# A copy of outputs behind the signs, and the last batch's restacks from two queues

## The chip, the cores and the metric

The kernel runs on one core of one Trainium2 chip. The metric is the device time of one execution in microseconds. Before the change it is 613.03 us, the median of three runs (612.97 to 613.81).

A core has four compute engines with programs of their own: TensorE (PE, with its weight loads as PEld), VectorE (DVE), ScalarE (ACT) and GpSimd (POOL). SyncE (SP) only issues transfers. A row with SPq or ACTq is the issue of a DMA by SyncE or by ScalarE; the transfers themselves run on 16 DMA engines. Engines wait for one another by semaphores.

## The reference

Inputs are q, k, v and complex decays a for 4 batches, 8 heads, 768 times and 48 channels, and the weights of two feed-forward parts.

```python
mag = np.sqrt(a_re * a_re + a_im * a_im)
scale = np.minimum(mag, 0.999) / (mag + 1e-06)
for t in range(S):                       # a linear recurrence with complex decays
    new_re = ar * S_re - ai * S_im
    new_im = ar * S_im + ai * S_re
    S_re, S_im = new_re + k[t] v[t]^T, new_im
    y[t] = q[t] @ S_re
x = y as (3072, 384)
d = exp(x @ phi), normalised over the tokens          # soft mixture of 8 experts, 4 slots each
slot_out[e] = relu(slot_input[e] @ w1[e]) @ w2[e]     # 8 x (384 x 1024 and 1024 x 384)
x = softmax(x @ phi) @ slot_out
out = relu(x @ w_in) ** 2 @ w_out                     # 384 x 2048 and 2048 x 384
```

## The kernel before

The recurrence is worked in chunks of 128 times: 6 per batch, 24 in all, numbered n from 0. Within a chunk the decays are turned into running products, so that the chunk becomes ordinary matrix products: scores of keys and queries (L1180), masked; outputs (L1220, L1223); and the state that goes on to the next chunk (L1198, L1201). Batches and stages count from 0 too.

The program is written by hand for each engine, as one list of instructions in a fixed order; there is no scheduler. Each engine's loop runs over stages p from 0 to 4 and places c from 0 to 5. In stage p VectorE makes the decay products of batch p, while all engines work on chunk n = 6 (p - 1) + c of the batch before. Stage 2 therefore runs chunks 6 to 11, stage 3 chunks 12 to 17, stage 4 chunks 18 to 23 with no products left to make. Behind it come the experts (355 to 392 us), whose weights are 25 MB, and the last part (392 to the end).

For each chunk, in this order:

- VectorE multiplies keys and queries by their products into `xout` (`key_query`, L934, twice, with `weigh`, L916, between them), writes the chunk's turn of the state (`build_turn`, L946) and later masks the scores in two halves (`apply_mask`, L955), the second of which waits for the second key copy.
- `stack(n)` copies `xout` by six DMAs of 128 KB into `stk` (L276): three for the part c = 0 and three for c = 1. The scores wait for all six (the semaphore `stacked`). The product of chunk n + 2 waits for them too.
- TensorE runs the scores of n, then the outputs of n - 1, the next state, the turn of the outputs (L1259) and their logits (L1242). Between them stand filler matmuls (L1166); in stage 4 nearly none, but 20 ahead of the scores of chunk 18.
- ScalarE copies the transposed keys out of PSUM in two halves (`copy_kt`, L471), the outputs (`copy_y`, L487), the state (L477), the turned outputs (L503) and the raw logits (`copy_raw`, L494).

At place 4 of a stage ScalarE squares the products (`product_squares`, L430, two of 1728 columns and two of 576), which VectorE sums (L873). At place 5 ScalarE takes logs (L436) and an exponential (L449) and then, in stages 0 to 2, makes the sign planes of the next batch: three operations for each of three planes (`signs`, L461, L462, L464). VectorE's first product of a batch (L822) waits for all nine. The four small rows L905 to L908 write the turn factors `gd`, which `stack_turns` restacks into `gst` by six DMAs (L286); `build_turn` of the next batch's first chunk waits for these.

ScalarE's queue also loads expert weights, as half matrices of 768 KB (`load_half`, L371) or quarters (`load_part`, L377); a half is issued at the head of each place of stage 3. The SyncE queue loads the other matrices (L291) once it has issued the last restack.

Of the kernel before, what the change touches and what calls it, by code (L numbers as in the profile page):

```python
# [16 lines left out]
B, H, S, D = 4, 8, 768, 48  # L17
CH = 128
# [24 lines left out]
def program(nc, a_all, xq_all, v_all, phi, w1, w2, w_in, w_out, out):  # L43
    with ExitStack() as ctx:
# [187 lines left out]
        def has_turn(n):  # L232
            return n % NC < NC - 1
# [18 lines left out]
        def _(sp):  # L252
# [16 lines left out]
            def stack(n):  # L269
                sp.wait_ge(kq_ready, 2 * (n + 1))  # L270
                if n >= NST:
                    sp.wait_ge(y_done, n - NST + 1)
                for c in range(2):
                    for t in range(DT):
                        k = c * R1 + t
                        sp.dma_start(stk[k:k + DT * (DL - 1) + 1:DT, n % NST, :, 0:2 * CH], xout[:, n % NOUT, c, t])\  # L276
                          .then_inc(stacked[n % NST], 16)

            def stack_turns(b):
                sp.wait_ge(chain, C_ALL * (b + 1))  # L280
                if b:
                    sp.wait_ge(rot_ready, (NC - 1) * b)
                for c in range(2):
                    for t in range(DT):
                        k = c * R1 + t
                        sp.dma_start(gst[k:k + DT * (DL - 1) + 1:DT],  # L286
                                     gd[:, c, t].rearrange("p c g -> p (c g)")).then_inc(g_stacked, 16)
# [77 lines left out]
        def _(act):  # L365

            def load_half(i):

                k, half = EARLY[i // 2], slice(i % 2 * KM * FE // 2, (i % 2 + 1) * KM * FE // 2)
                src = (w2 if k % 2 else w1)[k // 2].rearrange("p a b -> p (a b)")  # L370
                act.dma_start(wt[k][:, half], src[:, half]).then_inc(ld_w[k], 16)  # L371

            def load_part(k, i, j):

                part = slice(i * KM * FE // 4, j * KM * FE // 4)
                src = (w2 if k % 2 else w1)[k // 2].rearrange("p a b -> p (a b)")
                act.dma_start(wt[k][:, part], src[:, part]).then_inc(ld_w[k], 16)  # L377

            def take_squares(b, t):
                act.wait_ge(ld_raw[t], 16 * (b + 1))  # L380
# [177 lines left out]
            for p in range(B + 1):  # L558
                for c in range(NC + 2 * (p == B)):
# [7 lines left out]
                    if p == B - 1:  # L567
                        if c == 0:
                            act.wait_ge(an_ready, DT * B)
                        load_half(c)  # L570
                    if prepares:
                        if c < 2:
                            take_squares(p + 1, c)
# [14 lines left out]
                        copy_kt(n, 0)  # L588
                    if pair is not None:
                        copy_flipped(2 * pair)  # L590
                    if p < B and late:
                        product_squares(p, 0, 1)
                    if 0 <= n < NT and has_turn(n):
                        copy_kt(n, 1)
                    if p == B and c < NC:
                        if c == 0:
                            act.wait_ge(chain, C_ALL * B)
                            act.wait_ge(kq_ready, 2 * NC * (B - 1))
                            load_part(6, 3, 4)
                        if c >= 2:  # L600
                            load_half(NC + c)

                    if p == B and c == 1:
                        load_part(10, 0, 2)
# [16 lines left out]
                    if c == NC - 1 and prepares:  # L621
                        log_sums(p, 0)
                        log_sums(p, 1)
                        table()
                        exponential(p, 0, 1)
                    if 1 <= n < NT:
                        copy_y(n - 1)
                    if c == NC - 1 and prepares:
                        signs(p + 1)
                    if c == NC - 1 and p < B:  # L630
                        exponential(p, 1, NC - 1)
                    if pair is not None:
# [915 lines left out]
```

## Time and profile before

| | |
|---|---|
| median of the runs | 613.03 us |
| the profiled execution | 619.11 us |
| its span | 617.4 us |
| TensorE busy | 523.8 us (85%) |
| VectorE busy | 393.0 us (64%) |
| ScalarE busy | 336.5 us (55%) |
| stages 1 to 4 | 60 to 355 us |
| experts | 355 to 392 us |
| last part | 392 to 617 us |

The profile is taken on one execution, which lasted 6.1 us longer than the median of the others. The shares of busy time are means over stages that have different limits; what a wait costs is read in its stage. In a row, the number in brackets with an arrow is the time for which the engine stood idle ahead of it, and what ended that. The granted clock is TensorE's, as a share of 2.4 GHz.

### The profile page before, as it was taken

To read this page: it belongs to the slowest core of one execution; us is meant where nothing else is said; L and a number is where in the kernel's file an instruction comes from. 1 tells how busy PE (TensorE), PEld (TensorE's weight loads), DVE (VectorE), ACT (ScalarE), POOL (GpSimd) and SP (SyncE) were. 2 spreads that over 40 slices of the span, in tenths; PEclk is the share of its full clock that TensorE was granted. 3 is DMA by queue.
4 is the path that set the end of the run, shared out by engine and by line. 5 is a ranking of instruction groups with operands and counts; after the bars stand their busy time and mean duration, and the time that the engine had idled before them with its cause. 6 is when DMAs were issued, how large, how long until landed. Compare 5 with 4: busy or idle time off the path is not lost.

```text
span 617.4 us, 11733 instructions
## 1 busy us (share of the span) xinstructions
PE 523.8 (85%) x4572; PEld 396.8 (64%) x4572; DVE 393.0 (64%) x651; ACT 336.5 (55%) x590; POOL 138.3 (22%) x118
## 2 busy tenths in 40 slices
PE   1420569995989759988899999999999999999997
PEld 1210247774667547766688844578888888888886
DVE  5899998998998899893553351499433333333322
ACT  6865624795558923384243412676556555565653
POOL 7000000000000000000000000166655555555553
PEclk9975779997999969997898999999999999999999
DMA  7400656547767377976787999400101001010101
GB/s 272 153 1 0 180 157 134 123 99 191 212 156 149 92 166 200 213 187 142 158 214 202 389 428 427 197 1 2 53 0 53 0 1 51 2 51 2 51 1 51
DMA packets 41607, 79.59 MB, mean 129 GB/s; under 512 B 7376, under 2 KB 29008, under 8 KB 40400
## 3 DMA queue, kind: packets, MB, share of 16 engines
q1 hardware_dynamic: 39104, 67.44, 38.6%
q10 hardware_dynamic: 2448, 11.40, 5.8%
q8 instruction: 36, 0.59, 0.4%
q14 instruction: 19, 0.16, 0.1%
HBM read 55.12 MB, written 4.72 MB: 97 GB/s over the span
## 4 chain that ended last, share of the span: by engine, by line
PE 61%; DVE 18%; DMA 7%; ACT 6%; issue 4%; SPq 3%; DVEq 0%; ACTq 0%
PE ps L1477 10%; PE ps L1473 10%; PE ps L1474 10%; PE ps L1180 8%; DMA stk<-xout 5%; PE ps L1166 3%; PE ps L1447 3%; SPq L276 3%; DVE tt L838 3%; DVE big L844 2%; DVE tt L840 2%; PE ps L1223 2%; PE ps L1220 2%; DVE xout L934 2%; PE ps L1367 2%
## 5 line engine op out<-in xcount | busy, mean ns | idle before, releaser
L1145 DVE TENSOR_TENSOR qs<-rs 128x512 f32<-128x512 f32 x96 | 82.7, 862 | 118.8 <-ACT rs L707 118.8
L768 POOL TENSOR_TENSOR hlo<-qs,hhi 128x512 fp32r<-128x512 f32 x96 | 126.1, 1314 | 125.4 <-DVE qs L1145 120.2
L1180 PE MATMUL ps<-stk 112*128 112x224 f32 (+1 forms) x384 | 87.0, 388 | 29.7 <-DMA stk<-xout 29.7
L1473 PE MATMUL ps<-hhi,who 128*128 128x512 f32 x285 | 111.0, 389 | 0.0
L1474 PE MATMUL ps<-hhi,wlo 128*128 128x512 f32 x285 | 110.9, 389 | 0.0
L1180 PEld LDWEIGHTS ps<-stk 112*128 112x128 f32 x384 | 76.8, 218 | 42.0 <-DMA stk<-xout 33.7
L707 ACT ACTIVATE rs<-ps 128x512 f32<-128x512 f32 x96 | 57.4, 598 | 82.2 <-PE ps L1447 82.1
L1166 PE MATMUL ps<-ident 128*32 128x512 bf16 x256 | 71.6, 396 | 32.0 <-DVE xout L934 32.0
L1477 PE MATMUL ps<-hlo,who 128*128 128x512 f32 x285 | 80.5, 391 | 0.1
L760 POOL MEMSET sinz<- 128x768 f32 x1 | 0.7, 738 | 337.9 <-PE ps L1223 337.9
L711 ACT ACTIVATE hhi<-rs 128x512 fp32r<-128x512 f32 x96 | 60.8, 633 | 3.1
L1477 PEld LDWEIGHTS ps<-hlo,who 128*128 128x128 f32 x285 | 53.2, 188 | 12.1 <-POOL hlo L768 1.3
L1473 PEld LDWEIGHTS ps<-hhi,who 128*128 128x128 f32 x285 | 53.5, 188 | 11.2
L1474 PEld LDWEIGHTS ps<-hhi,wlo 128*128 128x128 f32 x285 | 53.5, 188 | 11.1
L1166 PEld LDWEIGHTS ps<-ident 128*32 128x32 bf16 x256 | 20.8, 98 | 55.0 <-issue 41.7
L471 ACT ACTIVATE kts<-ps 128x384 f32<-128x384 f32 x40 | 19.3, 486 | 61.6 <-PE ps L1180 61.6
L955 DVE TENSOR_TENSOR asb<-ps,mask 128x512 f32<-128x512 f32 x48 | 32.7, 687 | 30.8 <-ACT kts L471 24.3
L934 DVE TENSOR_TENSOR xout<-big,xq 128x768 f32<-128x768 f32 x48 | 45.8, 953 | 0.5
L1447 PE MATMUL ps<-cst,ust 128*128 128x512 f32 x96 | 37.4, 392 | 0.2 <-DVE ust L1127 0.2
L1223 PE MATMUL ps<-asb,vr 128*48 128x128 f32 x384 | 35.4, 272 | 0.0
L1220 PE MATMUL ps<-stk,st 112*48 112x128 f32 x320 | 31.8, 276 | 0.0
L1242 PE MATMUL ps<-xts,phs 112*32 112x128 f32 x576 | 26.4, 281 | 4.3 <-issue 4.1
(161 smaller groups left out, 809.5 us busy)
## 6 DMA issues: line engine op xcount, KB each, us to landing
stk<-xout SPq DMA_DIRECT2D x144, 128.0 KB, 3.9
wt<-in_w SPq DMA_DIRECT2D x8, 1536.0 KB, 16.8
big<-in_a_all SPq DMA_DIRECT2D x12, 768.0 KB, 5.6
xq<-in_xq SPq DMA_DIRECT2D x24, 384.0 KB, 4.6
wt<-in_w ACTq DMA_DIRECT2D x12, 768.0 KB, 5.8
vr<-in_v_all SPq DMA_DIRECT2D x24, 192.0 KB, 4.4
out<-ost SPq DMA_DIRECT2D x5, 768.0 KB, 3.5
wins<-in_w_in SPq DMA_DIRECT2D x1, 3072.0 KB, 23.1
```

The source lines that it names most:

```text
L707: nc.scalar.activation(rs[:, i % NQS, :], ps[:, i % 2, :], ACT.Relu).then_inc(relu_ready, 1)
L711: nc.scalar.activation(hhi[:, i % NHS, :], rs[:, i % NQS, :], ACT.Square).then_inc(hi_ready, 1)
L768: pool.tensor_tensor(hlo[:, i % NHS, :], qs[:, i % NQS, :], hhi[:, i % NHS, :].bitcast(F32), ALU.subtract).then_inc(lo_ready, 1)
L934: dve.tensor_tensor(o, e, x, ALU.mult).then_inc(kq_ready, 1)
L1145: dve.tensor_tensor(qs[:, i % NQS, :], rs[:, i % NQS, :], rs[:, i % NQS, :], ALU.mult).then_inc(sq_ready, 1)
L1166: nc.tensor.matmul(ps[P - SL:P, bank, :], idb[:, 0:SL], idle, start=True, stop=True)
L1180: last = nc.tensor.matmul(ps[:, h // 2, h % 2 * SK:h % 2 * SK + cols], x[:, 0:CH], x[:, CH:CH + cols], start=True, stop=True)
L1223: last = nc.tensor.matmul(y, vr[:, n % NV, h * D:(h + 1) * D], asb[:, n % 2, h], start=(c == 0), stop=True)
L1447: nc.tensor.matmul(ps[:, i % 2, :], ust[:, f * P:(f + 1) * P], cst[:, t * TW:(t + 1) * TW], start=True, stop=True).then_inc(g_done, 1)
L1473: nc.tensor.matmul(accs[k], wh[k], hi, start=(f == 0), stop=False)
L1474: nc.tensor.matmul(accs[k], wl[k], hi, start=False, stop=False)
L1477: last = nc.tensor.matmul(accs[k], wh[k], lo, start=False, stop=(f == F2B - 1))
```

## The change

Five things are done, all in the programs of SyncE and ScalarE:

- The sign planes of the next batch stand ahead of the copy of outputs `copy_y(n - 1)` at place 5 of stages 0 to 2.
- At place 4 of stages 0 to 3 the second key copy stands ahead of the second large square.
- In stage 4 SyncE issues only the three restack DMAs of c = 0 for each chunk. Those of c = 1 are issued by ScalarE: chunk 18's at the head of place 0, and chunk n + 1's behind the second key copy of chunk n.
- The turn factors of batch 3 are restacked by three DMAs on each queue; ScalarE's three stand behind the raw copy of place 4 and ahead of `copy_y` at place 5 of stage 3.
- The half matrices of stage 3 go out as 0; 1 and 2; 3; 4; 5; none, at places 0 to 5. A quarter that was loaded at place 0 of stage 4 goes out at place 1.

```diff
@@ SyncE: stack(n), stack_turns(b)
-                for c in range(2):
+                for c in range(1 if n >= NT - NC else 2):
...
-                for c in range(2):
+                for c in range(1 if b == B - 1 else 2):
@@ ScalarE: new
+            def stack(n):
+                act.wait_ge(kq_ready, 2 * (n + 1))
+                act.wait_ge(y_done, n - NST + 1)
+                for t in range(DT):
+                    k = R1 + t
+                    act.dma_start(stk[k:k + DT * (DL - 1) + 1:DT, n % NST, :, 0:2 * CH], xout[:, n % NOUT, 1, t])\
+                       .then_inc(stacked[n % NST], 16)
+
+            def stack_turns(b):
+                act.wait_ge(chain, C_ALL * (b + 1))
+                act.wait_ge(rot_ready, (NC - 1) * b)
+                for t in range(DT):
+                    k = R1 + t
+                    act.dma_start(gst[k:k + DT * (DL - 1) + 1:DT], gd[:, 1, t].rearrange("p c g -> p (c g)")).then_inc(g_stacked, 16)
@@ ScalarE: the loop
                     if p == B - 1:
                         if c == 0:
                             act.wait_ge(an_ready, DT * B)
-                        load_half(c)
+                        for i in ((0,), (1, 2), (3,), (4,), (5,), ())[c]:
+                            load_half(i)
+                    if p == B and c == 0:
+                        stack(n)
...
+                    if 0 <= n < NT and has_turn(n):
+                        copy_kt(n, 1)
                     if p < B and late:
                         product_squares(p, 0, 1)
-                    if 0 <= n < NT and has_turn(n):
-                        copy_kt(n, 1)
-                    if p == B and c < NC:
-                        if c == 0:
-                            act.wait_ge(chain, C_ALL * B)
-                            act.wait_ge(kq_ready, 2 * NC * (B - 1))
-                            load_part(6, 3, 4)
-                        if c >= 2:
-                            load_half(NC + c)
+                    if p == B and c < NC - 1:
+                        stack(n + 1)
+                    if p == B and c == 1:
+                        act.wait_ge(chain, C_ALL * B)
+                        act.wait_ge(kq_ready, 2 * NC * (B - 1))
+                        load_part(6, 3, 4)
+                    if p == B and 2 <= c < NC:
+                        load_half(NC + c)
...
                         exponential(p, 0, 1)
+                        signs(p + 1)
+                    if p == B - 1 and c == NC - 1:
+                        stack_turns(p)
                     if 1 <= n < NT:
                         copy_y(n - 1)
-                    if c == NC - 1 and prepares:
-                        signs(p + 1)
```

ScalarE's program at the end of stage 2 and the start of stage 3, before (L449 the exponentials, xts the outputs, L461 to L464 the signs, three times over):

```order
L449 ACTIVATE big<-big 128x192x2
L487 ACTIVATE xts<-ps 128x512
L461 ACTIVATE big<-big 128x384
L462 ACTIVATE big<-big 128x384
L464 ACTIVATE big<-big 128x384
...
L449 ACTIVATE big<-big 128x192x10
L503 ACTIVATE xsb<-ps 128x384
L494 ACTIVATE eb<-ps 96x128
L371 DMA wt_75<-in_w 128x1536
```

and after, with the new line numbers (L466, L504, L478 to L481, L520, L511, L372 for the same operations):

```order
L466 ACTIVATE big<-big 128x192x2
L478 ACTIVATE big<-big 128x384
L479 ACTIVATE big<-big 128x384
L481 ACTIVATE big<-big 128x384
...
L504 ACTIVATE xts<-ps 128x512
L466 ACTIVATE big<-big 128x192x10
L520 ACTIVATE xsb<-ps 128x384
L511 ACTIVATE eb<-ps 96x128
L372 DMA wt_75<-in_w 128x1536
```

The outputs' copy has moved behind the nine signs; the half matrix `wt_75` stays behind the raw copy.

ScalarE's program from place 5 of stage 3 to place 1 of stage 4, before (the first row is the raw copy of chunk 15's logits, the kts rows are the two key copies of chunk 18):

```order
L494 ACTIVATE eb<-ps 96x128
L371 DMA wt_79<-in_w 128x1536
L487 ACTIVATE xts<-ps 128x512
...
L494 ACTIVATE eb<-ps 96x128
L509 ACTIVATE eb<-eb 32x256
...
L471 ACTIVATE kts<-ps 128x384
L377 DMA wt_81<-in_w 128x768
L487 ACTIVATE xts<-ps 128x512
```

and after:

```order
L511 ACTIVATE eb<-ps 96x128
L394 DMA gst<-gd 16x8x10 x3
L504 ACTIVATE xts<-ps 128x512
...
L511 ACTIVATE eb<-ps 96x128
L386 DMA stk<-xout 16x8x256 x3
L526 ACTIVATE eb<-eb 32x256
...
L488 ACTIVATE kts<-ps 128x384
L386 DMA stk<-xout 16x8x256 x3
L504 ACTIVATE xts<-ps 128x512
```

Where a half matrix stood, three DMAs of the turn factors stand now; chunk 18's three restack DMAs stand behind the raw copy of the second such row, and chunk 19's behind the second key copy of chunk 18, where the quarter `wt_81` was.

SyncE's program at the end of stage 3 and in stage 4, before and after:

```order
L286 DMA gst<-gd 16x8x10 x6
L276 DMA stk<-xout 16x8x256 x6
L262 DMA xq<-in_xq 128x768
L267 DMA vr<-in_v_all 128x384
...
L276 DMA stk<-xout 16x8x256 x12
L291 DMA wt_83<-in_w 128x3072
```

```order
L287 DMA gst<-gd 16x8x10 x3
L277 DMA stk<-xout 16x8x256 x3
L262 DMA xq<-in_xq 128x768
L267 DMA vr<-in_v_all 128x384
...
L277 DMA stk<-xout 16x8x256 x6
L292 DMA wt_83<-in_w 128x3072
```

The restacks are halved there, and six instead of twelve DMAs stand last ahead of the first whole weight matrix.

## Rows read from the trace of the kernel before

**Rows 1.** Busy us by stage; after engines clock, DMA share, GB/s.

```profile
132.00:205.00 73.00, 63.17 (x836) 46.96 (x826) 68.58 (x129) 49.45 (x93) 0.00 (x0) 0.95 0.64 159
355.00:392.00 37.00, 34.85 (x326) 16.63 (x329) 11.70 (x20) 7.90 (x15) 0.29 (x1) 1.00 1.01 424
```

**Rows 2.** Timeline of ScalarE, end of stage 1: start us, us, line, operation, [idle].

```profile
136.37 0.56 ACT L449 ACTIVATE big<-big 128x384 f32<-128x384 f32 x1
137.60 0.60 ACT L487 ACTIVATE xts<-ps 128x512 f32<-128x512 f32 x1 [0.67 <-PE ps L1223]
138.09 0.52 ACT L461 ACTIVATE big<-big 128x384 f32<-128x384 f32 x1
```

**Rows 3.** Waits of the whole span: us in total, times, longest.

```profile
DVE a L822 <- ACT big L464: 4.8, 3, 1.8
```

**Rows 4.** Timeline of VectorE and ScalarE, ends of stages 2 and 3.

```profile
200.61 0.69 DVE L955 TENSOR_TENSOR asb<-ps,mask 128x512 f32<-128x512 f32 x1 [1.32 <-ACT kts L471]
...
272.26 0.49 ACT L471 ACTIVATE kts<-ps 128x384 f32<-128x384 f32 x1
272.41 1.96 DVE L873 TENSOR_TENSOR big<-big 128x1728 f32<-128x1728 f32 x1 [0.98 <-ACT big L430]
```

**Rows 5.** Timeline of ScalarE's queue: the first half matrix of stage 3.

```profile
214.75 0.34 ACTq L371 DMA_DIRECT2D wt<-in_w  x1
```

**Rows 6.** Chain of waits: start us, us from a last DMA's issue to landing.

```profile
215.80 7.28 DMA stk<-xout
...
280.70 9.69 DMA gst<-gd
...
298.83 6.33 DMA stk<-xout
...
318.40 6.91 DMA stk<-xout
```

**Rows 7.** Line L276, 225 to 229.3 us (chunk 13's six): issue to landing.

```profile
DMA to landing us min/median/max: 2.9/3.6/4.0
```

**Rows 8.** Chunk 14's restack: timeline of SyncE's queue, and issue to landing.

```profile
235.86 3.98 SPq L276 DMA_DIRECT2D stk<-xout  x6
...
DMA to landing us min/median/max: 4.1/4.2/5.0
```

**Rows 9.** Timeline of TensorE: scores of chunks 14 and 18 to 23.

```profile
245.06 3.29 PE L1180 MATMUL ps<-stk 112*128 112x224 f32 x16
...
294.26 3.29 PE L1180 MATMUL ps<-stk 112*128 112x224 f32 x16
...
305.21 4.98 PE L1180 MATMUL ps<-stk 112*128 112x224 f32 x16 [1.86 <-DMA stk<-xout]
...
314.28 3.29 PE L1180 MATMUL ps<-stk 112*128 112x224 f32 x16
...
325.35 4.98 PE L1180 MATMUL ps<-stk 112*128 112x224 f32 x16 [1.58 <-DMA stk<-xout]
...
335.30 3.29 PE L1180 MATMUL ps<-stk 112*128 112x224 f32 x16
...
344.72 2.05 PE L1180 MATMUL ps<-stk 112*128 112x128 f32 x16
```

**Rows 10.** Stretch of chunk 19's scores, columns as in rows 1.

```profile
306.00:308.00 2.00, 2.00 (x7) 1.82 (x6) 0.00 (x0) 0.00 (x0) 0.00 (x0) 0.50 1.16 160
```

**Rows 11.** Timeline of ScalarE, chunks 18 and 19.

```profile
290.76 0.27 ACT L494 ACTIVATE eb<-ps 96x128 f32<-96x128 f32 x1
...
297.94 0.33 ACTq L377 DMA_DIRECT2D wt<-in_w  x1
...
311.25 0.60 ACT L487 ACTIVATE xts<-ps 128x512 f32<-128x512 f32 x1 [0.53 <-PE ps L1223]
```

**Rows 12.** Timeline of SyncE's queue: the first whole weight matrix.

```profile
338.76 0.60 SPq L291 DMA_DIRECT2D wt<-in_w  x1
```

**Rows 13.** ScalarE's half matrix of 338.92 (L371): issue to landing.

```profile
DMA to landing us min/median/max: 8.3/8.3/8.3
```

## The prediction

> **What bounds the kernel now.** I read the stages first [rows 1]. In stage 2 of the recurrence (132 to 205 us) VectorE is busy 68.6 of 73 us: its decay products set the pace, and whatever makes it wait there is paid in full. In the weight stage (355 to 392) TensorE is busy 34.9 of 37 us and the DMA engines move 424 GB/s; the change touches nothing there. So I look only at waits before 355.
>
> Then the waits. VectorE waits three times at the head of a batch's products (L822) for the last sign plane (L464), 4.8 us together, at most 1.8 each [rows 3]. In ScalarE's program the copy of outputs L487 stands ahead of the nine sign operations: it comes at 137.60, though the exponential of 136.37 has ended at 136.93, and the signs begin at 138.09 [rows 2]. At the end of stages 2 and 3 VectorE waits for ScalarE once more, 1.32 us for a key copy and 0.98 us for a square [rows 4]. The chain of waits then runs through restacks: the last DMA of chunk 12's lands 7.28 us after its issue, where half a weight matrix went out in the middle of the six [rows 5, 6], against 2.9 to 4.0 for an undisturbed restack [rows 7]. In stage 4 the chain has the turn factors' restack (9.69), chunk 19's (6.33) and chunk 21's (6.91) [rows 6]; TensorE is idle 1.86 and 1.58 us before the scores of 19 and 21 and then takes 4.98 us for them, where others of that shape take 3.29 [rows 9]. The granted clock there is 0.5 [rows 10], the lower level, 1.2 GHz.
>
> **Signs ahead of the copy.** Removed: the wait for, and the time of, L487 ahead of the signs, 138.09 - 136.93 = 1.2 us, at the heads of stages 2 and 3. The first of the three waits of [rows 3] has no copy ahead of it and stays. The copy itself comes later by the nine signs (0.52 each at most [rows 2]), some 4 us; TensorE's turn and logits, which wait for it, are followed by a longer restack wait, so this is hidden, until that wait is under about 4 us. The 1.2 us at the head of stage 2 are a gain of all that follows, since VectorE is full [rows 1].
>
> **Key copy ahead of the second square.** Both orders end at the same time, so the square now ends where the copy ended, about 200.6, and the mask of 0.69 [rows 4] has run by then: VectorE gains 0.6 at the end of stage 2. The same in stage 1 is swallowed, since the signs behind it hang on ScalarE, which has the same work as before. At the end of stage 3 VectorE already waits for the square, and the copy put ahead takes 0.49 [rows 4]: 0.45 is lost. Bounds of either: 0 and 0.7.
>
> **Chunk 12's restack.** Its product is 1.2 + 0.6 = 1.8 us earlier. The half matrix is issued behind L494, which now hangs on the later copy: by my estimate 1.5 us later against the restack, after its last issue instead of in its middle. The landing of 7.28 becomes anything down to 4.0 [rows 6, 7]; I take 4.0, since what was issued well before the half landed undisturbed. TensorE could start 1.8 + 3.3 = 5.1 early. But now VectorE limits: it is 1.8 + 0.6 (the rest of stage 3's signs) = 2.4 early. Chunk 14's last DMA is issued at 239.2 and lands about 4.2 later [rows 8], 243.4, for scores at 245.06 [rows 9]: slack 1.6, so TensorE can be 4.0 early there at most. Ahead of that restack there are now two halves instead of one; this costs between 0 and 1.9 us (768 KB at 424 GB/s [rows 1]). I take 0.5: **3.5 us** are left at the end of stage 3, of 1.3 (landing stays, halves cost 0.5) to 4.0.
>
> **Stage 4**, in times of the trace of before, with that lead left aside. Turn factors: the half that was issued during their restack is gone, and three of six go out on ScalarE's queue, so the wait behind the 9.69 us mostly goes. What is late next is chunk 18. TensorE's scores start at 294.26 behind filler matmuls [rows 9], with the restack landed. Now three of its six DMAs stand in ScalarE's program behind the raw copy L494 of 290.76 [rows 11], which comes 0.45 later; its semaphore comes a little ahead, so I put the first issue at 290.9. At 0.64 us from issue to issue the third goes at 292.2 and lands 3.3 later (2.9 to 4.0 [rows 7]): 295.5. This costs 1.2.
>
> From there ScalarE's half of each restack is issued when the second key copy's wait is over, as the weight load of 297.94 was [rows 11]: 1.3 us to the third issue and 3.3 to land, 4.6 after the scores' end. From scores to scores TensorE takes, with idle time and the lower clock taken out of [rows 9]: 18 to 19 10.95 - 1.86 = 9.1; 19 to 20 9.07 - 1.69 = 7.4; 20 to 21 11.07 - 1.58 = 9.5; 21 to 22 9.95 - 1.69 = 8.3; 22 to 23 9.4. Scores are 3.3 of it, so 4.1 to 6.2 us are left for the 4.6: about covered. But ScalarE's copy of outputs (311.25 after chunk 19 [rows 11]) now stands behind three issues, 1.7 us later. Between 0 and 1.7 are paid; I take 1.1, and 0.2 after chunk 21. Scores: 18 at 295.5, 19 at 304.6, 20 at 313.1, 21 at 322.6, 22 at 331.1, and 23 could be at 340.5, 4.2 ahead of 344.72.
>
> Chunk 23 will not be, I think. The Sync queue has only three restack DMAs left and then turns to the weights: those of 338.76 [rows 12] go out at about 331.5, 3.4 MB ahead of ScalarE's last three restack DMAs at 334.4 to 335.7. A DMA that meets weights lands late: 7.28, 9.69, 6.33, 6.91 [rows 6], and a half matrix among all those weights took 8.3 [rows 13]. With 7.3 it lands at 343.0, TensorE has been idle 2.5 us, and the scores of 23, 2.05 us at the full clock, take 2.05 x 4.98 / 3.29 = 3.1 [rows 9]. So 344.72 becomes 343.0 + 1.05, a gain of 0.6; 0.4 off for a slow issue on ScalarE: **0.2 us**, between -2 (landing 9.7) and 4.2.
>
> A rule of the Trainium skill ("DMA: Bandwidth & Descriptors", section "Queues, rings and completion order") bears on this: each DMA engine goes round between the queues that have work and drains a packet of descriptors before it turns to the next. By that the three small restack DMAs each wait for a turn of the weights, and 343 is likelier than 340.5; the late landings of the trace agree. The same page ("Issuing engines are not separate DMA queues") says that a second issuing engine saves only issue time: by that a restack could gain 3 x 0.64 = 1.9 us, and nothing in transfer.
>
> **Sum.** 3.5 + 0.2 = 3.7 us. The stages behind it do the same work, and their weights go out earlier. The profiled execution lasts 619.1 us with a span of 617.4; the median is 613.03. No term hangs on that difference, so 613.03 - 3.7 = **609.3**.
>
> **Rivals.** (a) *The weights don't hold up chunk 23.* For it: they are on another queue, and chunk 14's restack behind a half landed in 5.0 at most [rows 8]. Against: [rows 6, 13]. Gain 3.5 + 4.2 = 7.7: 605.3. (b) *Little change.* Chunk 12's restack is hit as before, since its last issue still comes about 0.5 us ahead of the half, as the turn factors' last did (9.69): lead 1.3, stage 4 near 0: 611.7 to 613.5. (c) *Slower: ScalarE's half is always the last to arrive and the clock falls.* The place is the scores of 18, 20 and 22, which ran at 3.29 us; at 4.98 each chunk 23 could be scored at 340.5 + 5.1 = 345.6 at best, its restack, issued 3.4 + 1.7 us later than in the forecast, lands near 348, and with 1.05 for the clock stage 4 loses 4.4 us (3 if it lands sooner) against a lead of 1.8. It decides from the second fall of the clock on: 614.2 to 615.7. For it: idle times of 1.6 and 1.9 us were enough [rows 9, 10]. Against: filler matmuls stand ahead of 18, and the idle times worked out above are 1.1 at most. (d) *It doesn't do what it says* at the signs, since they also wait for the normalised planes; these end ahead of each sign's turn, so this has no case of its own.
>
> **How the numbers follow.** Forecast 0.48 (its own range 607.5 to 611.5), (a) 0.22, (b) 0.15, (c) 0.15. The range leaves out the best of (a) and the worst of (c): 604.0 to 614.4. A measurement of this kernel can tell about 0.2%, 1.2 us, from no change. Faster by more: forecast, (a) and a little of (b), 0.72; within: most of (b), 0.14; slower: (c), 0.14.
>
> **What would show it.** Signs: the wait at L822 falls from 1.8 to about 0.5 in stages 2 and 3. Squares: no wait for the key copy at stage 2's end, one for the square at stage 3's. Chunk 12: a landing near 4. Stage 4: the turn factors' wait under 3 us; from the scores of 18 to those of 22 some 36 us instead of 41, 19 and 21 at 3.29; then a restack wait of 2 to 3 us before 23. Wrong would be a restack wait above 1.5 us before 18 or 20 with scores at 4.98, or chunk 23 without a wait.

## The result: slower, by twelve microseconds

The changed kernel takes 625.45 us (median of 6 runs, 623.8 to 627.31), the kernel before 613.42 us beside it: a ratio of 1.0201, with a 95% interval of 1.0173 to 1.023. I had forecast 609.3 us and a range up to 614.4. The profiled execution lasts 623.8 us with a span of 622.1.

**Scores in stage 4 of the changed kernel**, timeline of TensorE (start us, us, line, operation, [idle ahead of it]), to be held against [rows 9]:

```profile
291.74 3.29 PE L1202 MATMUL ps<-stk 112*128 112x224 f32 x16 [1.02 <-DMA stk<-xout]
...
300.76 3.29 PE L1202 MATMUL ps<-stk 112*128 112x224 f32 x16
...
309.65 3.29 PE L1202 MATMUL ps<-stk 112*128 112x224 f32 x16
...
320.05 3.29 PE L1202 MATMUL ps<-stk 112*128 112x224 f32 x16
...
328.76 3.29 PE L1202 MATMUL ps<-stk 112*128 112x224 f32 x16
...
348.10 3.68 PE L1202 MATMUL ps<-stk 112*128 112x128 f32 x16 [9.05 <-DMA stk<-xout]
```

Up to chunk 22 all looks as forecast: 6.5 us ahead of the trace of before, none of the rows at 4.98. Then TensorE stands idle for 9.05 us ahead of chunk 23, and the scores that follow take 3.68 instead of 2.05 us. The granted clock says why (columns as in [rows 1]):

```profile
336.00:344.00 8.00, 3.05 (x34) 1.34 (x31) 0.42 (x1) 3.26 (x9) 0.00 (x0) 0.83 1.02 349
344.00:348.00 4.00, 0.00 (x0) 0.00 (x0) 0.00 (x0) 0.00 (x0) 0.00 (x0) 0.50 0.99 311
```

TensorE stands idle, its clock is at the lower level (0.50, 1.2 GHz) from 344 on, and the DMA engines are full. What fills them, and what waits, is in the timelines of the queues and the chain of waits. First SyncE's weight loads, then ScalarE's three restack DMAs for chunk 23, then the chain from the last of the three:

```profile
328.92 0.62 SPq L292 DMA_DIRECT2D wt<-in_w  x1
329.58 0.70 SPq L298 DMA_DIRECT2D wt<-in_w  x1
330.33 0.81 SPq L292 DMA_DIRECT2D wt<-in_w  x1
```

```profile
332.44 2.24 ACTq L386 DMA_DIRECT2D stk<-xout  x3
```

```profile
334.06 14.00 DMA stk<-xout
```

A DMA of 128 KB takes 14.00 us to land. The other two of the three landed 8.8 and 13.1 us after their issue. SyncE's own next load waits for that landing (348.07; it was 342.42 before).

Up to stage 3 most signs of the prediction are there. At the end of stage 1 ScalarE's copy now stands behind the signs (139.61 behind 139.18, to be held against [rows 2]). VectorE's waits for the last sign plane, and the scores of chunk 12, answer to [rows 3] and [rows 6]:

```profile
DVE a L844 <- ACT big L481: 3.7, 3, 1.3
```

```profile
219.94 3.29 PE L1202 MATMUL ps<-stk 112*128 112x224 f32 x16 [1.26 <-DMA stk<-xout]
```

The wait ahead of chunk 12's scores, 9.64 us before, is 1.26 us. The waits for the sign plane fell by less than forecast; the section on signs and key copy has the cause. For the turn factors the forecast was a wait under 3 us: their restack lands 3.23 us after its last issue instead of 9.69, but VectorE still waits 5.50 us for it (10.02 before, and 2.96 in the second profile of the unchanged kernel below).

### The profile page after: what moved, and what is told of

Its sections match the earlier page's. It is cut to its first block, busy times and chain, and to the rows that moved or that the text cites. A ratio compares the mean times of both kernels' runs of the same rounds, so it can differ in the third digit from the quotient of the medians.

```text
span 622.1 us, 11740 instructions
## 1 busy us (share of the span) xinstructions
PE 523.0 (84%) x4572; PEld 394.1 (63%) x4572; DVE 393.0 (63%) x651; ACT 335.9 (54%) x590; POOL 138.2 (22%) x118
## 4 chain that ended last, share of the span: by engine, by line
PE 59%; DVE 16%; ACT 9%; DMA 7%; issue 5%; ACTq 2%; SPq 2%; DVEq 0%
PE ps L1499 11%; PE ps L1495 10%; PE ps L1496 10%; PE ps L1202 8%; DMA stk<-xout 5%; PE ps L1469 4%; DVE tt L860 3%; DVE tt L862 3%; DVE big L866 3%; PE ps L1188 3%; PE ps L1264 2%; PE ps L1389 2%; PE ps L1411 2%; SPq L277 2%; PE ps L1242 1%
## 5 line engine op out<-in xcount | busy, mean ns | idle before, releaser
L1202 PE MATMUL ps<-stk 112*128 112x224 f32 (+1 forms) x384 | 81.4, 371 | 25.9 <-DMA stk<-xout 25.7
L1188 PE MATMUL ps<-ident 128*32 128x512 bf16 x256 | 74.0, 407 | 32.8 <-DVE xout L956 32.8
L1202 PEld LDWEIGHTS ps<-stk 112*128 112x128 f32 x384 | 72.6, 208 | 37.2 <-DMA stk<-xout 31.1
L1264 PE MATMUL ps<-xts,phs 112*32 112x128 f32 x576 | 28.2, 294 | 4.5 <-issue 4.5
```

The lines of the kernel that those rows point to most:

```text
L1188: nc.tensor.matmul(ps[P - SL:P, bank, :], idb[:, 0:SL], idle, start=True, stop=True)
L1202: last = nc.tensor.matmul(ps[:, h // 2, h % 2 * SK:h % 2 * SK + cols], x[:, 0:CH], x[:, CH:CH + cols], start=True, stop=True)
L1264: last = nc.tensor.matmul((last_lgt if m == NT - 1 else lgt_ps)[g:g + SL], phs[0:XR, u, :], xts[0:XR, m % 2, u, :], start=(u == 0), stop=( ...
```

## A second profile of before

The two medians are 12.0 us apart, the two profiled executions only 4.7. So the first experiment was the kernel before, unchanged.

> The kernel before once more, unchanged, for a second profile. The medians of the changed kernel and of this one lie 12.0 us apart, the two profiled executions only 4.7. Theory: the first profile of before was a slow execution, and another one has a span of about 611.5 with the scores of chunk 23 some us earlier than 344.72. Rival: the span is near 617 again, that is, a profiled execution of before is always some 5 us longer than a timed one, and the profiled one of the changed kernel is not.

Measured: 611.77 us, span 610.0. Its scores in stage 4:

```profile
292.34 3.29 PE L1180 MATMUL ps<-stk 112*128 112x224 f32 x16
301.36 3.29 PE L1180 MATMUL ps<-stk 112*128 112x224 f32 x16
308.75 3.29 PE L1180 MATMUL ps<-stk 112*128 112x224 f32 x16
319.77 3.29 PE L1180 MATMUL ps<-stk 112*128 112x224 f32 x16 [1.54 <-DMA stk<-xout]
328.04 3.29 PE L1180 MATMUL ps<-stk 112*128 112x224 f32 x16
337.47 2.05 PE L1180 MATMUL ps<-stk 112*128 112x128 f32 x16
```

These six rows show a gain in the forecast that wasn't there to be had. Chunk 23 is scored at 337.47 instead of 344.72, and 5.3 of these 7.25 us arise from chunk 18 on, where [rows 9] has two waits with a lower clock behind them, at chunks 19 and 21. In this execution the wait ahead of 21 is there (1.54 us), the one ahead of 19 is not, and the scores take 3.29 us at both. From 18 to 22 it takes 35.7 us, the trace I predicted from 41.0, the changed kernel 37.0. So in an execution near the median two queues had nothing to win there; they lost a little over 1 us. And chunk 23 comes 10.6 us later than here, not 3.4. With the 1.6 us by which its scores take longer that is 12.3 us, about what the medians are apart.

## Chunk 23 and the weights

Five kernels take the placing of chunk 23's last three DMAs apart. They are built on two bases: the changed kernel, and "the first part", which is the changed kernel with every restack and the quarter of stage 4 put back as before, so that only signs, key copy and the halves of stage 3 differ. Ratios are to the kernel before on the same chip; microseconds worked out from them are the ratio's distance from 1 times 612. The ratios need not be the quotient of the two medians.

**Chunk 23 back on SyncE, the rest as changed:**

```diff
-for c in range(1 if n >= NT - NC else 2):
+for c in range(1 if NT - NC <= n < NT - 1 else 2):
...
-if p == B and c < NC - 1:
+if p == B and c < NC - 2:
     stack(n + 1)
```

SyncE's wait ahead of `load_part(10, 2, 4)` takes in chunk 22's landing here, since that load overwrites what chunk 22's DMAs read.

> The changed kernel, but all six restack DMAs of chunk 23 are issued by SyncE, ahead of its weight matrices; chunks 18 to 22 stay on two queues. Theory (the loss is the three restack DMAs of chunk 23 that meet the weights): the last lands about 3.5 us after its issue, scores of chunk 23 start near 338.5 instead of 348.10 and take 2 us, and the time falls by 9 to 11 us to 614 to 616. Rival (the loss lies elsewhere, or comes back later, since the DMA engines are full from 336 on and the weights have to arrive all the same): the scores move, the time falls by under 5 us.

Measured: 616.21 us, ratio 1.0076 (1.0047 to 1.0105). No long wait is left ahead of chunk 23, and 1.25% or 7.6 us of the 12.3 are gone, less than the 9 to 11 of the theory and more than the rival's 5. It is still 4.7 us slower than before: something else in the change costs as well.

**SyncE waits for chunk 23's landing ahead of its first weight matrix:**

```diff
-sp.wait_ge(kq_ready, 2 * NT)
+sp.wait_ge(stacked[(NT - 1) % NST], 96 * ((NT - 1) // NST + 1))
 load_w(8)
 load_part(5, 3, 4)
 load_w(7)
```

> The changed kernel, chunk 23's three DMAs still on ScalarE's queue, but SyncE waits for their landing before it issues the first weight matrix (3.4 MB go out some 8 us later). Theory (the transfers ahead of them on the other queue): landing 3.5 to 5 us after the issue of 334, scores of chunk 23 near 338.5 to 339.5, time 8 to 11 us under the changed kernel's. Rival (ScalarE's own queue, with half matrices of 325.36 and 326.01 ahead, delays them): landing stays above 8 us, scores after 342, under 5 us gained.

Measured: 617.93 us, ratio 1.0107 (1.006 to 1.0155), so 5.8 us under the changed kernel, where I had expected 8 to 11. In its trace the three DMAs, still on ScalarE's queue, land 4.7 us after issue at most and chunk 23 is scored at 336.81:

```profile
L385 ACTq DMA_DIRECT2D stk<-xout x3: 572/617/622, 330.6 to 331.9; - x3
...
DMA to landing us min/median/max: 3.5/3.8/4.7
```

So ScalarE's queue is not at fault by itself. But holding the weights back is paid for in the experts. TensorE waits there for a weight matrix (a wait that the profile shows as issue; the matrix lands at 371.38), and the product that follows takes 4.08 us (2.78 in the first part):

```profile
371.47 4.08 PE L1388 MATMUL ps<-wt,sinz 128*32 128x512 f32 x24 [3.26 <-issue]
```

**The first part alone:**

> Signs, key copy and the half matrices of stage 3 as in the changed kernel, all restacks on SyncE's queue and the quarter at place 0 as before. Theory: the lead of 2.5 to 3.3 us at the end of stage 3 holds, stage 4 takes as long as before, and the time is 2.5 to 3.5 us under that of before (610 to 611). Rival: the turn factors' restack meets the same halves and takes the lead back: within 1 us of before.

Measured: 609.27 us, ratio 0.9949 (0.9927 to 0.9971), 3.1 us faster. Its scores of chunk 18 start at 292.17, those of 23 at 336.26.

**The first part, and chunk 23's three DMAs on ScalarE:**

```diff
 # SyncE, to the first part
-for c in range(2):
+for c in range(1 if n == NT - 1 else 2):
 # ScalarE, behind the second key copy
+if p == B and c == NC - 2:
+    stack(n + 1)
```

> The kernel with signs, key copy and halves changed and all restacks on SyncE (609.3 us), plus one thing: the last three restack DMAs of chunk 23 are issued by ScalarE, so that SyncE's three weight loads (3.4 MB) go out ahead of them. Theory (this placing alone is the main loss): they land 11 to 14 us after their issue, scores of chunk 23 start at 345 to 348 instead of 336.3, the time is 618 to 622. Rival (the two-queue restacks of chunks 18 to 22 are what costs, the one of chunk 23 only shows it): under 612.

Measured: 621.02 us, ratio 1.014 (1.0074 to 1.0206). This single placing turns -3.1 us into +8.6, known to about 4 us either way. The profiled execution is the slowest of the four (625.27) and has one more loss, a wait of 1.95 us ahead of chunk 20 with scores of 6.34 us.

```profile
L386 ACTq DMA_DIRECT2D stk<-xout x3: 613/637/659, 334.8 to 336.2; - x3
...
DMA to landing us min/median/max: 7.3/10.6/12.2
```

**The same with one weight matrix ahead instead of three loads:** `load_part(5, 3, 4)` and `load_w(7)` are moved behind SyncE's wait for chunk 23's landing.

> As the run with chunk 23's part on ScalarE, but only one weight load (1.5 MB) is issued ahead of it; the quarter and the second matrix wait until it has landed. Theory (the delay is the bytes that stand ahead on the DMA engines, so it is proportional): landing 6 to 8 us after the issue, scores of chunk 23 near 341, time 612 to 615. Rival (a fixed toll for meeting any load on the other queue): landing 11 us or more, as with three loads.

Measured: 612.84 us, ratio 1.0022 (0.9985 to 1.0059).

```profile
L385 ACTq DMA_DIRECT2D stk<-xout x3: 617/657/660, 329.5 to 330.9; - x3
...
DMA to landing us min/median/max: 6.4/6.4/6.7
```

That makes a series: the longest landing is 4.7 us with no load of SyncE ahead, 6.7 with 1.5 MB, 12.2 and 14.0 with 3.4 MB. The loads differ in number (none, one, three) as they do in bytes.

**The three DMAs behind the same loads, in one queue.** Does a small transfer suffer because it is in the other queue, or because of the bytes ahead?

```diff
 load_w(8)
 load_part(5, 3, 4)
 load_w(7)
+for t in range(DT):
+    sp.dma_start(stk[R1 + t:R1 + t + DT * (DL - 1) + 1:DT, (NT - 1) % NST, :, 0:2 * CH],
+                 xout[:, (NT - 1) % NOUT, 1, t]).then_inc(stacked[(NT - 1) % NST], 16)
```

> Signs, key copy and halves changed, all restacks on SyncE, but the last three DMAs of chunk 23 are issued by SyncE behind its three weight loads (3.4 MB), in the one queue. Theory (what costs is the bytes that are in the DMA engines ahead of the three, whichever queue they are in): landing 10 to 13 us after the issue, scores of chunk 23 near 343 to 346, the time 617 to 621, as with these three on ScalarE's queue (621.0). Rival (two queues take turns unequally, so that a small DMA beside large ones in another queue fares worse than behind them in the same one): landing 8 us or less, since 3.4 MB at 424 GB/s take 8.0 us from the first issue, and a time under 616.

Measured: 622.1 us, ratio 1.0162 (1.0121 to 1.0204). The chain of waits:

```profile
328.96 14.19 DMA stk<-xout
```

14.19 us from the one queue, 14.00 and 12.23 from the other. The rival (8 us or less) falls, and a queue of its own gives the small transfer no protection. But it isn't so that what was issued before is served before. In this kernel a half matrix that ScalarE issued at 327.99 landed at 338.23, ahead of the whole matrix that SyncE had issued at 327.24 (341.83). And the arithmetic of the bytes ahead falls short: in the changed kernel the engines move 329 GB/s from 334.06 to 348.06, which is 4.6 MB, more than SyncE's three loads together, and these had been going out since 328.92. ScalarE's own loads, issued behind the three DMAs, are among it: its queue moved 1.12 MB from 334.7 to 348, and the three are 0.39.

The Trainium skill ("DMA: Bandwidth & Descriptors", section "Queues, rings and completion order") has the engines go round between queues. These landings agree, and so does the kernel with the cut loads further down: both queues are served by turns, and the small transfer still comes last, 0.46 us behind SyncE's last matrix in the changed kernel (348.06 and 347.60) and 1.32 us behind it here (343.15 and 341.83). Its other statement, that a second issuing engine saves issue time only ("Issuing engines are not separate DMA queues"), agrees with them too.

## The other restacks from two queues

**Turn factors and chunk 18 only**, on the first part (SyncE issues all six of chunks 19 to 23; ScalarE's `stack(n + 1)` is left out).

> Signs, key copy and halves changed, and of the two-queue restacks only the turn factors' and chunk 18's; chunks 19 to 23 on SyncE. Theory: the scores of chunk 18 wait 1 us more, the filler matmuls ahead of them cover nothing of it, and the time is 610 to 611.5, 1 to 2 us above the kernel with all on SyncE (609.3); with the 5.5 us of chunks 19 to 22 that makes the 6.9 us of all. Rival (the turn factors from two queues gain what I predicted): 608.5 or less.

Measured: 610.12 us, ratio 0.999 (0.9964 to 1.0017), 2.5 us above the first part, with an uncertainty of about 2 us. The predicted wait at chunk 18 is there; the other 1.4 us show in no wait of this trace:

```profile
290.73 3.29 PE L1200 MATMUL ps<-stk 112*128 112x224 f32 x16 [1.07 <-DMA stk<-xout]
```

**Chunks 19 to 22 only**, on the first part (turn factors, 18 and 23 on SyncE).

> Signs, key copy and halves changed, chunks 19 to 22 restacked from two queues, turn factors and chunks 18 and 23 on SyncE. Theory (ScalarE's three issues ahead of the copy of outputs delay TensorE's turn, and no clock fall is there to be saved): scores of 18 to those of 22 take 36.4 us instead of 34.7, time 611 to 614, 2 to 4.5 above the kernel with all on SyncE. Rival (as I predicted: two queues help when a restack is late): 608 or less.

Measured: 614.83 us, ratio 1.0038 (1.0006 to 1.0071), 5.4 us above the first part. From the scores of 18 to those of 22 it takes 38.0 us (34.7 in the first part). TensorE's idle times in stage 4 and in the experts:

```profile
306.82 0.60 PE L1278 MATMUL ps<-ident,xts 112*128 112x112 f32 x4 [1.19 <-ACT xts L505]
309.13 3.29 PE L1199 MATMUL ps<-stk 112*128 112x224 f32 x16 [0.70 <-DMA stk<-xout]
326.70 0.60 PE L1278 MATMUL ps<-ident,xts 112*128 112x112 f32 x4 [0.55 <-ACT xts L505]
```

```profile
371.53 1.92 PE L1386 MATMUL ps<-wt,sinz 128*32 128x512 f32 x16 [2.47 <-issue]
```

Two things are paid: TensorE waits for ScalarE's copy of outputs, which stands behind the three issues (1.19 and 0.55 us), and a weight matrix comes 2.5 us late in the experts, for which the first part waits 0.21 us. Less is moved in stage 4; the same stretches of the first part and of this kernel:

```profile
305.00:320.00 15.00, 14.38 (x257) 12.26 (x254) 8.81 (x12) 6.33 (x17) 0.00 (x0) 1.00 0.95 256
320.00:335.00 15.00, 14.90 (x257) 12.90 (x257) 5.06 (x7) 6.19 (x16) 0.00 (x0) 1.00 0.84 263
```

```profile
305.00:320.00 15.00, 12.96 (x207) 10.10 (x203) 7.24 (x11) 6.09 (x16) 0.00 (x0) 1.00 0.79 182
320.00:335.00 15.00, 14.45 (x243) 13.11 (x244) 5.44 (x8) 5.43 (x14) 0.00 (x0) 1.00 0.86 231
```

(256 - 182 + 263 - 231) x 15 us is 1.6 MB less moved by 335, 3.8 us at the 424 GB/s of [rows 1]. The matrix that TensorE waits for lands at 371.44; in the first part it lands at 367.79.

**The three behind the copy of outputs instead of ahead of it:**

```diff
-if p == B and c < NC - 2:
-    stack(n + 1)
...
 if 1 <= n < NT:
     copy_y(n - 1)
+if p == B and c < NC - 2:
+    stack(n + 1)
```

> The kernel with chunks 19 to 22 restacked from two queues (614.8), with ScalarE's three DMAs behind its copy of outputs instead of ahead of it. Theory A (the 5.5 us are ScalarE's issue time ahead of the copy): TensorE's waits for the copy (1.19 and 0.55 us) are gone, no other takes their place, 610 to 612. Rival B (two queues cost by the late landing and by weights that arrive later): restack waits of 1 to 3 us stand ahead of the scores of chunks 19 to 22 and the time is 614 or more.

Measured: 628.08 us, ratio 1.0256 (1.022 to 1.0291), the slowest of all. The waits for the copy are gone and restack waits stand in their place, 1.02 us ahead of chunk 19 and more ahead of 20, 21 and 22:

```profile
311.66 5.70 PE L1199 MATMUL ps<-stk 112*128 112x224 f32 x16 [3.61 <-DMA stk<-xout]
...
326.25 4.98 PE L1199 MATMUL ps<-stk 112*128 112x224 f32 x16 [2.02 <-DMA stk<-xout]
...
341.34 6.21 PE L1199 MATMUL ps<-stk 112*128 112x224 f32 x16 [4.43 <-DMA stk<-xout]
```

Neither of the two places tried on ScalarE is a good one: ahead of its copy they delay the turn, behind it they come too late. The test isn't a clean one for theory B, since a weight load of the same queue now stands ahead of the three as well.

**Issues without restacks** (`q` is an eighth of a matrix; the semaphore's target is raised to match):

```diff
-load_half(NC + c)
+for j in range(4):
+    part = slice(((NC + c) % 2 * 4 + j) * q, ((NC + c) % 2 * 4 + j + 1) * q)
+    act.dma_start(wt[k][:, part], src[:, part]).then_inc(ld_w[k], 16)
```

> Signs, key copy and halves changed, all restacks on SyncE, and each of the four half matrices of stage 4 cut into four DMAs on ScalarE's queue: the same bytes, twelve issues more ahead of the copy of outputs of chunks 19 to 22, and no restack on ScalarE. Theory A (what chunks 19 to 22 lose from two queues is ScalarE's issue time ahead of the copy of outputs): 1 us more of ScalarE at each place, of which two of four are paid: 611 to 612.5. Rival B (it is the restacks' transfers beside the weights, which then arrive late): 609.3 as without it.

Measured: 621.92 us, ratio 1.0159 (1.0126 to 1.0191). Both expectations missed, and the trace says where. In stage 4 little is lost: the scores of chunk 22 start at 322.9, where the first part has 326.85, TensorE waits for nothing on the way, and only chunk 23 has a wait of 1.46 us. The loss is in the experts:

```profile
365.17 4.14 PE L1409 MATMUL ps<-wt,hts 128*32 128x384 f32 x32 [8.30 <-issue]
```

So three more issues ahead of the copies of outputs 19 to 22 are hidden (the place of chunk 19, where the longest of the waits above stood, had none in this kernel). What isn't hidden is how the weights come. Here is the piece of 192 KB that the experts wait for, the last of four, then the three whole matrices that SyncE issued behind it:

```profile
L622 ACTq DMA_DIRECT2D wt<-in_w x1: 453/453/453, 337.4 to 337.4; - x1
...
DMA to landing us min/median/max: 27.6/27.6/27.6
```

```profile
L292 SPq DMA_DIRECT2D wt<-in_w x3: 328/432/432, 339.8 to 340.6; - x3
...
DMA to landing us min/median/max: 15.3/19.1/22.9
```

The piece landed at 365.08, just ahead of the product at 365.17. All three matrices, issued later, landed earlier, at 355.07, 359.27 and 363.49. The four pieces landed at 352.43, 356.63, 360.85 and 365.08, each 1.6 us behind a matrix of SyncE (the first behind that of 350.85): a piece, a matrix, a piece, a matrix. The queues' packets from 345 to 352 (q1 is SyncE's queue, q10 ScalarE's; packets, MB, share of the engines) show the same turns:

```profile
q1 hardware_dynamic: 238, 2.57, 87.3%
q10 hardware_dynamic: 240, 0.35, 13.8%
```

As many packets from either queue, but seven times the bytes from SyncE's. By these landings it is the turns that made the cut load late; the same half matrix, uncut, landed 9.7 us after its issue in the first part. The turns also fit chunk 23, whose three small DMAs stood in ScalarE's queue while SyncE's held whole matrices, better than an order of issue does; for the restacks themselves no run tries them apart.

## Signs, key copy and halves apart

All four on the kernel before, with restacks as there.

**Signs alone** (`signs(p + 1)` ahead of `copy_y(n - 1)`), twice, the second time with more runs.

> The kernel before with one change, the signs ahead of the copy of outputs at place 5 of stages 0 to 2. My prediction's term: 1.2 us at the head of stage 2 and a chunk 12 that is 1.2 us sooner and perhaps lands sooner than 7.28 us. Theory: chunk 12's long restack wait (9.8 us of idle TensorE) falls to about 1.2 by this alone, since the half matrix no longer goes out in the middle of the six, and the time is 2.5 to 3.5 us under before. Rival (the key copy does as much): 1 to 1.5 us under before.

Measured: 606.61 us, ratio 0.9939 (0.9913 to 0.9965), 3.7 us under before.

> Signs alone once more, with more runs, as the fastest version so far: 606.5 to 608 us, a ratio to before of 0.991 to 0.995, so faster than the kernel before and than signs with key copy (607.9 to 608.4).

Measured: 608.19 us, ratio 0.994 (0.9913 to 0.9966). VectorE's waits for the last sign plane, which took 4.9 us in the second profile of before:

```profile
DVE a L821 <- ACT big L464: 2.4, 3, 1.3
```

They stood at 1.79 us at the heads of stages 2 and 3 and are 0.52 and 0.61 there now. From the one head to the other VectorE takes 71.6 us in both profiles of signs alone, 72.7 in both of before. So the term of 1.2 us at each head is as forecast.

**The key copy alone** (`copy_kt(n, 1)` ahead of `product_squares(p, 0, 1)`).

> The kernel before with one change, the second key copy ahead of the second large square. My prediction's terms are +0.6 us at the end of stage 2 and -0.45 at the end of stage 3: within 0.6 us of before, and no wait of the mask for the key copy at the end of stage 2. Rival (the 1.3 us by which signs alone are faster than signs and key copy are real): 1 us or more slower than before.

Measured: 611.68 us, ratio 0.9992 (0.9969 to 1.0016). The mask of chunk 11 (198.34) has no wait for it any more, where [rows 4] has 1.32 us; a wait of 0.67 us for the square stands behind it instead. But the waits for the last sign plane grow:

```profile
DVE a L822 <- ACT big L464: 6.2, 3, 2.4
```

What VectorE gains at the mask it waits longer for the signs, since ScalarE has the same work as before: 2.44 us instead of 1.79 at the heads of stages 2 and 3.

**Signs and key copy**, twice.

> Signs and key copy only; the half matrices of stage 3 one by one as before, all restacks on SyncE. My prediction's terms: without the earlier halves nothing changes at chunk 12 (the half still goes out behind the raw copy), chunk 14's restack has one half ahead instead of two (0 to 1.9 us sooner): 607.5 to 609.5. Rival (halves one place sooner are worth something at chunks 18 and the turn factors): 610 to 611.5.

Measured: 608.41 us, ratio 0.9948 (0.9912 to 0.9984).

> Signs and key copy alone once more, with more runs, to tell whether it is the fastest: 608.4 us and a ratio to before of 0.993 to 0.995. Rival (the halves one place sooner are worth something): no faster than 609.3.

Measured: 607.9 us, ratio 0.9945 (0.9925 to 0.9965).

No run shows a gain by anything but the signs. It is not at the signs that most of it is seen, but at the scores of chunk 12, first in the second profile of before, then with signs alone; with the key copy alone the wait is 7.94 us.

```profile
221.20 6.26 PE L1180 MATMUL ps<-stk 112*128 112x224 f32 x16 [9.80 <-DMA stk<-xout]
```

```profile
218.18 4.98 PE L1179 MATMUL ps<-stk 112*128 112x224 f32 x16 [1.75 <-DMA stk<-xout]
```

The copy of outputs, put behind the signs, holds back what stands behind it in ScalarE's program, the half matrix. Issue of chunk 12's six restack DMAs, issue of the half, and the last landing in the chain, first in the second profile of before, then with signs alone:

```profile
210.39 3.79 SPq L276 DMA_DIRECT2D stk<-xout  x6
...
212.66 0.33 ACTq L371 DMA_DIRECT2D wt<-in_w  x1
...
213.58 7.58 DMA stk<-xout
```

```profile
210.44 3.80 SPq L276 DMA_DIRECT2D stk<-xout  x6
...
215.33 0.33 ACTq L371 DMA_DIRECT2D wt<-in_w  x1
...
213.63 4.50 DMA stk<-xout
```

The restack goes out at the same time in both. In the one the half comes out in the middle of the six, in the other 1.1 us behind the last, and the landing falls from 7.58 to 4.50 us. In this pair of executions the lead of 3 us at chunk 12 is all in the landing and none of it in an earlier product, though the wait at the head of stage 2 is 1.27 us shorter: the execution of signs alone had come to that head so much later (VectorE's first product there starts at 140.29, at 140.33 in before). In the other profile of signs alone it starts at 139.30, and the restack goes out at 209.44.

The intervals do not tell signs alone (-3.7 us both times) from signs and key copy (-3.2 and -3.4) or from these and the halves (-3.1). What the halves do is seen in one place, the scores of chunk 14. Eleven kernels have them changed; nine show a restack wait there, of 0.57 to 3.41 us, and in three of these (waits of 2.42, 2.66 and 3.41) the scores then take 4.95 to 4.98 us. None of the seven profiles with the halves as before has a wait there. The first part:

```profile
242.01 4.98 PE L1196 MATMUL ps<-stk 112*128 112x224 f32 x16 [2.42 <-DMA stk<-xout]
```

The kernel with signs alone has the lowest ratio. It beats the kernel before by 0.6% in both measurements, with one of the five things that the change does; from signs with key copy it isn't told apart.

## Why the prediction was wrong

- **Signs and chunk 12: right.** Forecast 3.5 us of lead, measured 3.1 for the first part by its ratio; single profiles spread by more than that at the scores of chunk 18. The landing near 4 (4.50) and the place of the gain were as told, and with signs alone the waits at the heads fell from 4.9 to 2.4 us, the 2.4 of the forecast.
- **Key copy: 0.6 us that was no gain.** The step "VectorE gains 0.6 at the end of stage 2" failed. I had let the same gain be swallowed in stage 1, since the signs behind it hang on ScalarE, but not in stage 2, where they do so as well. Both heads wait 0.65 us longer with the key copy alone, and beside the signs it puts their 2.4 us back to 3.7. Chunk 12's product comes 0.67 us sooner by it, VectorE's next batch doesn't.
- **Halves: undersized.** I charged the two halves ahead of chunk 14's restack with 0.5 us, of 0 to 1.9. Waits of 0.57 to 3.41 us stood there in nine profiles of eleven, with 1.7 us more for the clock in three.
- **Chunk 23: the right collision, half its size.** The step "with 7.3 it lands at 343.0" failed; it landed at 348.06. The 7.3 was the landing of a restack that had met one half matrix of 0.77 MB, used for one that meets 3.4 MB. 3.4 MB at the 424 GB/s of [rows 1] are some 8 us by themselves, and with a landing of 4 on top that is 12. That sum could have been made from the rows shown and would have been much nearer, but it comes near 12.2 and 14.0 partly by luck: it counts loads that had been going out for 3 to 5 us as if none of them had moved, takes a rate of 424 where 329 was measured, and leaves out what ScalarE's queue moves in its turns. I took late landings as one kind of thing with one price, and the price goes by what both queues hold. The bounds (-2 to 4.2) were taken from the same rows, so the range missed too.
- **The waits at 19 and 21: a gain that was not there to be had.** The step "no term hangs on that difference" failed. The profiled execution was 6 us above its median, and 5.3 us of the difference lay in stage 4, where I let the change remove two waits. I subtracted from the median what only that one execution had lost. With 35.7 us from 18 to 22 instead of 41.0 the forecast of stage 4 has no gain to hide behind.
- **The price of two queues at 18 to 22: undersized.** I put 1.2, 1.1 and 0.2 us on it. The runs have 2.5 us for turn factors and chunk 18 and 5.4 for 19 to 22, together 7.9, and 7.8 is what the changed kernel with 23 on SyncE lies above the first part. The waits for the copy and at chunk 18 are of the size forecast (1.19, 0.55 and 1.07 us). What I left out are the weights, 2.3 us of wait in the experts; the rest isn't traced.
- **"The stages behind it do the same work, and their weights go out earlier": wrong.** The experts have no slack in their transfers. Held back 8 us (3.26 us of wait), moved later in stage 4 (2.47) or cut small (8.30), the weights cost 2 to 8 us there that no row before 355 shows.
- **The rivals.** The slower case (c) had the sign but not the mechanism: no clock fell at 18, 20 or 22. Rival (a), no delay at all for chunk 23, was given more chance than any slow case, against a row that spoke of 8.3 us.

The account doesn't close by simple addition. From the first part, chunk 23's placing costs 11.7 us alone and 7.6 when the other restacks are on two queues too; summed one by one the parts would give 16.5 us against 12.3 measured. The 11.7 us are known to about 4 us only, so the gap may be noise. If it is real, a kernel that is already late has less to lose to the same collision; no run shows that apart.

## What to carry to other kernels

A small transfer on the critical path has to be issued ahead of any large load, and not on another queue beside it: price its landing by all that both queues have to move until its turns are over, at the rate that the trace shows, plus its own landing, never by a typical late one. Cutting a transfer into small pieces beside large loads of the other queue makes it later. Before a gain is read from waits of one profiled execution that lies above the median, take a second one, and give no credit for waits that the median execution may not have. When a load is moved, look at the stage that needs it, however far behind.

## What I had not expected of the hardware

- Two issuing queues give a small transfer no protection: 14.19 us behind 3.4 MB in the same queue, 14.00 and 12.23 in the other.
- The two queues take turns by packets, not by bytes: 238 packets with 2.57 MB from the one and 240 with 0.35 MB from the other, and a piece of 192 KB landed behind three matrices of 1536 KB that were issued after it.
- Executions of one kernel differ in where the clock falls. The same scores of chunk 19 took 4.98 us in one profile of before and 3.29 in the other, with a wait of 1.86 us in the one and none in the other; ahead of 21, waits of 1.58 and 1.54 us went with 4.98 and 3.29. Two waits of almost the same length, one with the lower clock behind it and one without.
- Full DMA engines are not a rate: at shares of 1.01 and 1.02 the traces have 349 GB/s with restacks among the weights, 259 with restacks and loads of 192 KB, and 424 with whole matrices.
